# r's first scaling, the weight halves and the last level's mask copy moved in a fused attention and MLP kernel

## The diff under test

- VectorE runs `first_r` (and `first_k`) in the order of TensorE's jobs: `first_r` comes behind level 5's scaling and ahead of levels 3 and 1.
- The scores of the last level (l = 5) are copied into aT by ScalarE, in two plain copies of the 32x32 blocks that hold them (the whole block lies under the mask), behind the copies of r's turn; VectorE no longer takes that level.
- w_sg's turn is read by one ScalarE copy into a float32 tile that lies over the low half; high and low halves of w_sg are made from SBUF in slots 15 to 19. The halves of w_in go to slots 2 to 6, those of w_out to slots 20 and 21. On VectorE the low halves of slots below 12 run ahead of the slot's other jobs.
- TensorE's waits follow.

```diff
--- before.py
+++ after.py
@@ -68,7 +68,7 @@
         if slot % 2 == 0:
             jobs = [("kt", a - 3), ("w", a + 1), ("wm", a - 3), ("sg", a - 2), ("k", a + 1), ("sy", a - 3)]
         else:
-            jobs = [("r", a + 1), ("y", a - 3)]
+            jobs = [("r", a + 1), ("last", a - 2), ("y", a - 3)]
         jobs = [job for job in jobs if 0 <= job[1] < (C if job[0] == "sg" else NP)]
         return jobs + EARLY_DENSE.get(slot, [])
 
@@ -81,8 +81,13 @@
     turn_at = {job: n for n, job in enumerate(TURNS)}
     LEVEL_JOBS = [job for slot in range(SLOTS) for job in level_jobs(slot)]
 
+    TAKEN = [job for job in LEVEL_JOBS if job[1] < LEVELS - 1]
+
     def level_at(q, l):
         return LEVEL_JOBS.index((q, l))
+
+    def taken_at(q, l):
+        return TAKEN.index((q, l)) + 1
 
     DVE_R = 3
     RING = 3
@@ -91,8 +96,8 @@
     R_SCALES = [(0, 0)]
     for slot in range(SLOTS):
         K_SCALES += [(q, l) for q, l in level_jobs(slot) if l] + [(q, 0) for kind, q, *_ in side_jobs(slot) if kind == "k"]
+        R_SCALES += [(q, 0) for kind, q, *_ in side_jobs(slot) if kind == "r"]
         R_SCALES += [(q, l) for q, l in level_jobs(slot) if 0 < l < DVE_R]
-        R_SCALES += [(q, 0) for kind, q, *_ in side_jobs(slot) if kind == "r"]
     POOL_SCALES = [(q, l) for q, l in LEVEL_JOBS if l >= DVE_R]
 
     def k_at(q, l):
@@ -114,13 +119,17 @@
     def join_at(q, l):
         return JOINS.index((q, l)) + 1
 
-    SPLITS = {2: ("in", 0), 3: ("in", 1), 4: ("in", 2), 5: ("in", 3), 6: ("in", 4), 7: ("in", 5),
-              15: ("out", 0), 16: ("out", 1), 17: ("out", 2)}
-    LOW_SLOTS = [3, 4, 5, 6, 7, 8, 20, 20, 21]
-    PIECES = len(SPLITS)
+    HIGH_SLOTS = {("in", 0): 2, ("in", 1): 2, ("in", 2): 3, ("in", 3): 4, ("in", 4): 4, ("in", 5): 5,
+                  ("sg", 0): 15, ("sg", 1): 16, ("sg", 2): 16, ("sg", 3): 17, ("sg", 4): 17, ("sg", 5): 18,
+                  ("out", 0): 20, ("out", 1): 20, ("out", 2): 21}
+    LOW_SLOTS = {("in", 0): 3, ("in", 1): 3, ("in", 2): 4, ("in", 3): 5, ("in", 4): 5, ("in", 5): 6,
+                 ("sg", 0): 16, ("sg", 1): 17, ("sg", 2): 17, ("sg", 3): 18, ("sg", 4): 18, ("sg", 5): 19,
+                 ("out", 0): 21, ("out", 1): 21, ("out", 2): 21}
+    PIECE_LIST = list(HIGH_SLOTS)
+    PIECES = len(PIECE_LIST)
 
     def split_at(kind):
-        return max(n + 1 for n, piece in enumerate(SPLITS.values()) if piece[0] == kind)
+        return max(n + 1 for n, piece in enumerate(PIECE_LIST) if piece[0] == kind)
 
     def segments(q):
         found = []
@@ -169,6 +178,7 @@
         A_sg = W1 + 2 * IN
         wsg_h = at("wsg_h", [P, C, S], F32R, A_sg)
         wsg_l = at("wsg_l", [P, C, S], F32R, A_sg + SG)
+        wsg_f = at("wsg_f", [P, C, S], F32, A_sg + SG)
         A_out = A_sg + 2 * SG
         wout_h = at("wout_h", [P, FT, DM], F32R, A_out)
         wout_l = at("wout_l", [P, FT, DM], F32R, A_out + OUT)
@@ -314,7 +324,6 @@
         scores = sem("scores")
         k_even_out = sem("k_even_out")
         r_odd_out = sem("r_odd_out")
-        sg_low = sem("sg_low")
         k_scaled = sem("k_scaled")
         r_scaled_dve = sem("r_scaled_dve")
         r_scaled_pool = sem("r_scaled_pool")
@@ -324,6 +333,7 @@
         first_states = sem("first_states")
         states_laid = sem("states_laid")
         masked = sem("masked")
+        last_taken = sem("last_taken")
         increments = sem("increments")
         states = sem("states")
         mixed = sem("mixed")
@@ -401,6 +411,8 @@
             if kind == "in":
                 m, c = n // 2, slice(n % 2 * FH, (n % 2 + 1) * FH)
                 return win_l[:, m, c], win_raw[:, m, c], win_h[:, m, c]
+            if kind == "sg":
+                return wsg_l[:, n, :], wsg_f[:, n, :], wsg_h[:, n, :]
             return [t.ap().rearrange("p f d -> p (f d)")[:, n * FH:(n + 1) * FH] for t in (wout_l, wout_raw, wout_h)]
 
         def bank(kind, b, x):
@@ -651,7 +663,7 @@
                     nc.scalar.copy(ktok[:, :, :].rearrange("p (b c) x -> p b c x", b=2),
                                    src[:, :, 0:3 * ROWS].rearrange("p b (c x) -> p b c x", c=3)).then_inc(copied, 1)
                 else:
-                    nc.scalar.copy(wsg_h[:, :, q * P:(q + 1) * P].rearrange("p (b j) t -> p b j t", b=2),
+                    nc.scalar.copy(wsg_f[:, :, q * P:(q + 1) * P].rearrange("p (b j) t -> p b j t", b=2),
                                    src[:, :, 0:HF].rearrange("p b (j t) -> p b j t", j=3)).then_inc(copied, 1)
 
             for job in FIRST_TURNS:
@@ -665,6 +677,15 @@
                     act.wait_ge(states, q)
                 nc.scalar.copy(wm[0:ROWS, :, :], blocks(q, CH)[:, 0:SCAN].unsqueeze(1).broadcast_to([ROWS, D, SCAN])
                                ).then_inc(wm_spread, 1)
+
+            def take_last(q):
+
+                act.wait_ge(scores, level_at(q, LEVELS - 1) + 1)
+                act.wait_ge(masked, taken_at(q, LEVELS - 2))
+                for lo in (0, CH):
+                    ins = nc.scalar.copy(aT[q % 4][lo:lo + 32, :, :, 32:CH].rearrange("p c x t -> p (c x) t"),
+                                         old[lo:lo + 32, 0:HF].rearrange("p (m t) -> p m t", t=32))
+                ins.then_inc(last_taken, 1)
 
             def lay_states(q):
 
@@ -767,6 +788,15 @@
                         act.wait_ge(o_made, b * C)
                     nc.scalar.activation(ee[:, j, :], src[:, 0:DM], ACT.Sigmoid).then_inc(r_gate, 1)
 
+            def high_half(piece):
+                kind, n = piece
+                _, raw, hi = halves(piece)
+                if kind == "sg":
+                    act.wait_ge(copied, turn_at[("sg", C - 1)] + 1)
+                else:
+                    act.wait_ge(win_in if kind == "in" else wout_in, 16)
+                nc.scalar.copy(hi, raw).then_inc(w_high, 1)
+
             for slot in range(SLOTS):
                 for job in act_jobs(slot):
                     if job[0] == "y":
@@ -777,6 +807,8 @@
                         gelu_u(0, job[2])
                     elif job[0] == "wm":
                         spread_products(job[1])
+                    elif job[0] == "last":
+                        take_last(job[1])
                     elif job[0] == "sy":
                         lay_states(job[1])
                     else:
@@ -792,11 +824,9 @@
                 if slot == 19:
                     for j in range(C):
                         high_vn(0, j)
-                if slot in SPLITS:
-                    kind, n = SPLITS[slot]
-                    _, raw, hi = halves((kind, n))
-                    act.wait_ge(win_in if kind == "in" else wout_in, 16)
-                    nc.scalar.copy(hi, raw).then_inc(w_high, 1)
+                for piece in PIECE_LIST:
+                    if HIGH_SLOTS[piece] == slot:
+                        high_half(piece)
 
             for m in range(MT):
                 high_x(1, m)
@@ -884,7 +914,7 @@
                         mask_first[:, 0:CH].unsqueeze(1).unsqueeze(1).broadcast_to([P, 2, C, CH]),
                         young[:, :, 0:HF].rearrange("p b (m t) -> p b m t", t=CH))
                 else:
-                    dve.wait_ge(masked, level_at(q, l - 1) + 1)
+                    dve.wait_ge(masked, taken_at(q, l - 1))
                     if q == 0:
                         dve.wait_ge(mask_halved, 2)
                     ins = nc.vector.copy_predicated(
@@ -914,18 +944,9 @@
                     in1=ybanks[0:ROWS, 1, 0:D], op0=ALU.mult, op1=ALU.add).then_inc(states, 1)
 
             def low_half(n):
-                lo, raw, hi = halves(list(SPLITS.values())[n])
+                lo, raw, hi = halves(PIECE_LIST[n])
                 dve.wait_ge(w_high, n + 1)
                 nc.vector.tensor_tensor(lo, raw, hi.bitcast(F32), ALU.subtract).then_inc(w_low, 1)
-
-            def low_sg(n):
-
-                dve.wait_ge(copied, turn_at[("sg", n)] + 1)
-                c = slice(n * P, (n + 1) * P)
-                nc.vector.tensor_tensor(wsg_l[:, :, c].rearrange("p (b j) t -> p b j t", b=2),
-                                        turn[:, :, 0:HF].rearrange("p b (j t) -> p b j t", j=3),
-                                        wsg_h[:, :, c].bitcast(F32).rearrange("p (b j) t -> p b j t", b=2),
-                                        ALU.subtract).then_inc(sg_low, 1)
 
             def low_x(b, m):
                 dve.wait_ge(x_high, b * MT + m + 1)
@@ -1042,6 +1063,9 @@
             first_k(0)
             first_r(0)
             for slot in range(SLOTS):
+                for n, piece in enumerate(PIECE_LIST):
+                    if LOW_SLOTS[piece] == slot and slot < 2 * LEVELS:
+                        low_half(n)
                 for job in pe_jobs(slot):
                     if job[0] == "level":
                         q, l = job[1:]
@@ -1049,21 +1073,20 @@
                             scale_k(q, l)
                         if 0 < l < DVE_R:
                             scale_r(q, l)
-                        take_level(q, l)
```

(33 more changed lines are left out.)

## The program it belongs to

```python
# B=2, H=8, S=768, D=48
for t in range(S):                                     # 1: attention
    cur = einsum('bhd,bhe->bhde', u[None] * kt, vt)
    y[:, :, t] = einsum('bhd,bhde->bhe', rt, state + cur)
    state = wt[:, :, :, None] * state + einsum('bhd,bhe->bhde', kt, vt)
x = y.transpose(0, 2, 1, 3).reshape(B, S, 384)
h = gelu_tanh(x @ w_in); u, v = halves(h)              # 2: w_in [384,1024]
v_n = (v - mean(v)) / sqrt(var(v) + 1e-6) * g_ln
v_s = einsum('ts,bsd->btd', w_sg, v_n) + b_sg          #    w_sg [768,768]
x = x + (u * v_s) @ w_out                              #    w_out [512,384]
xk = mu_k * x + (1 - mu_k) * x_prev; xr = mu_r * x + (1 - mu_r) * x_prev
out = sigmoid(xr @ w_r) * (relu(xk @ w_k)**2 @ w_v)    # 3
```

## Baseline

| | |
|---|---|
| time, median of 3 runs | 423.65 us (422.62 to 425.02) |
| the profiled execution: its time, its span | 422.52 us, 420.8 us |
| PE busy | 368.8 us, 88% |
| PEld busy | 347.9 us, 83% |
| DVE busy | 260.1 us, 62% |
| ACT busy | 182.2 us, 43% |
| POOL busy | 125.0 us, 30% |
| granted TensorE clock, mean | 0.938 |

### Profiler output for the unedited kernel

How to read it: one execution, slowest core, us unless ns; L and a number is a source line. 1 busy time by engine, 2 the same in 40 slices (tenths; PEclk the granted TensorE clock), 3 DMA queues, 4 the chain that set the end, 5 groups by cost and what they waited for, 6 DMA issues and landing times.

```text
span 420.8 us, 9110 instructions
## 1 busy us (share of the span) xinstructions
PE 368.8 (88%) x3836; PEld 347.9 (83%) x3836; DVE 260.1 (62%) x380; ACT 182.2 (43%) x312; POOL 125.0 (30%) x141
## 2 busy tenths in 40 slices
PE   4656758879697899949999999999999999999997
PEld 3445647667596787849998999999999999999996
DVE  6467889797979983571645535998796311764011
ACT  3644627364554544543312406626783800565100
POOL 5936535271625732100000000520970000473000
PEclk9887869698888999959999999999999999999999
DMA  7997281716202101100100000305000011000011
GB/s 133 195 259 156 48 202 47 162 50 113 58 4 58 31 3 30 30 2 20 47 2 0 0 2 4 147 0 176 33 2 0 2 37 58 19 2 0 19 39 56
DMA packets 58840, 23.59 MB, mean 56 GB/s; under 512 B 52912, under 2 KB 56368, under 8 KB 58800
## 3 DMA queue, kind: packets, MB, share of 16 engines
q1 hardware_dynamic: 58800, 23.02, 22.1%
HBM read 18.29 MB, written 2.36 MB: 49 GB/s over the span
## 4 chain that ended last, share of the span: by engine, by line
PE 78%; issue 8%; ACT 6%; DVE 5%; SPq 1%; DMA 1%; POOL 0%; DVEq 0%; ACTq 0%; POOLq 0%
PE ps L1201 20%; PE ps L1202 19%; PE ps L1203 19%; PE ps L1192 4%; PE ps L1124 4%; PE ps L1188 3%; PE ps L1146 3%; PE ps L1134 2%; DVE kT L863 1%; PE ps L1157 1%; ACT ktok L651 1%; DVE sc L908 1%; PE ps L1129 1%; ACT rU L630 1%; ACT r L633 1%
## 5 line engine op out<-in xcount | busy, mean ns | idle before, releaser
L565 POOL TENSOR_TENSOR r<-r,wb 112x768 f32<-112x768 f32 x24 | 42.2, 1762 | 83.1 <-PE ps L1192 82.4
L613 POOL TENSOR_TENSOR sq_f<-sq_f 128x384 f32<-128x384 f32 x32 | 33.8, 1071 | 74.9 <-ACT sq_f L753 74.8
L863 DVE TENSOR_TENSOR kT<-kT,wb 112x384 f32<-112x384 f32 x40 | 37.9, 949 | 19.0 <-PE ps L1192 18.9
L1192 PE MATMUL ps<-r,kT 112*64 112x64 f32 x960 | 38.9, 238 | 7.1 <-DVE kT L863 4.3
L1192 PEld LDWEIGHTS ps<-r,kT 112*64 112x64 f32 x960 | 34.5, 150 | 12.7 <-issue 6.8
L1039 DVE TENSOR_TENSOR ot<-ps,ee 128x384 f32<-128x384 f32 x12 | 6.7, 558 | 54.6 <-PE ps L1203 54.6
L1024 DVE TENSOR_TENSOR sq_l<-sq_f,sq_h 128x384 fp32r<-128x384 f32 x32 | 27.7, 864 | 10.4 <-ACT sq_h L758 10.4
L1203 PE MATMUL ps<-xk_h,wk_l 128*128 128x384 f32 x96 | 32.2, 335 | 0.0
L1202 PE MATMUL ps<-xk_l,wk_h 128*128 128x384 f32 x96 | 32.2, 335 | 0.0
L1201 PE MATMUL ps<-xk_h,wk_h 128*128 128x384 f32 x96 | 32.2, 335 | 0.0
L1201 PE MATMUL ps<-wv_h,sq_h 128*128 128x384 f32 x96 | 32.1, 334 | 0.0
(11 more groups left out here) (146 smaller groups left out, 971.2 us busy)
## 6 DMA issues: line engine op xcount, KB each, us to landing
tok_w<-in_w_dram SPq DMA_DIRECT2D x16, 144.0 KB, 3.2
tok_k<-in_k_dram SPq DMA_DIRECT2D x16, 144.0 KB, 3.2
tok_r<-in_r_dram SPq DMA_DIRECT2D x16, 144.0 KB, 3.2
sgn<-in_moe_w_sg_dram SPq DMA_DIRECT2D x6, 384.0 KB, 3.9
vt<-in_v_dram SPq DMA_DIRECT2D x32, 72.0 KB, 2.6
out_dram<-ot SPq DMA_DIRECT2D x12, 192.0 KB, 1.9
xT<-yT SPq DMA_DIRECT2D x12, 144.0 KB, 2.6
win_raw<-in_moe_w_in_dram SPq DMA_DIRECT2D x1, 1536.0 KB, 7.5
```

The costliest lines, as they stand in the source:

```text
L565: nc.gpsimd.tensor_tensor(t, t, pair_of(h, 0, q).unsqueeze(1).unsqueeze(3).broadcast_to([ROWS, 2, S // (2 * h), h]), ALU.mult).then_inc(r_ ...
L613: nc.gpsimd.tensor_tensor(t, t, t, ALU.mult).then_inc(k_sq, 1)
L863: nc.vector.tensor_tensor(t, t, pair_of(h, 1, q).unsqueeze(2).broadcast_to([ROWS, S // (2 * h), h]), ALU.mult).then_inc(k_scaled, 1)
L1192: ins = nc.tensor.matmul(level_bank(l)[CHUNK[g], c * CH:(c + 1) * CH].rearrange("p (x t) -> p x t", x=2), kT[q % 4][0:ROWS, s], right2(r2[ ...
```

## Expected

The prediction took the slowest loop among PE, DVE and ACT handing over banks to set 19 us between pairs; 423.65 - 9.4 (loop gains) + 3.2 (norm, slot 15) + 1.5 (other losses) = 418.95, predicted 419.0 us, range 414.5 to 423.5.

## Timing with the edit

The kernel now needs 4.6% less time.

The kernel after took 404.7 us (median of 4 runs, 404.02 to 405.24) against 424.33 us (4 runs) for the kernel before on the same chip: ratio 0.9539, 95% interval 0.9499 to 0.958. That is 19.6 us less; the prediction had 4.7 us less and a range down to 414.5. The profiled spans are 420.8 and 403.4 us, and what follows divides those 17.4 us.

A forecast was written before the change was run, and what follows sets the result against it.

The forecast's parts named there:

- a term of 1.5 us: Whole kernel: 1.5 us charged for halves ahead of ktok, a lower PE clock after longer idle time, and the next limit.
- r's scaling holds w's turn, and moving it frees the turn: Before w's turn: PE waits 3.28 us for banks released by VectorE's scaling of r, ending at 113.70; the change advances it.
- ScalarE holds w's turn next, 2.1 us earlier: After the change ScalarE's copies hold w's turn, which could start near 111.7 instead of 113.8.
- Level 1's scaling of r ends later, at 113.0, so that a period gains about 2.0 us: Level 1's scaling, needed by level 2, moves from 111.82 to about 113.0, behind w's turn; a full period gains about 2.0 us.
- The gain of a period is the wait that goes: Loop periods: removed waiting counted as gain, 1.9, 1.2 and 2.1 us in slots 8, 10 and 12.
- Nothing in slot 14: Slot 14, after the gains of slots 8, 10 and 12: no gain counted.
- Slots up to 6, 1.7 us each in slots 4 and 6: Early loop: a gain of 1.7 us counted in each of slots 4 and 6, from the same wait, 3.46 us there.
- The stretch of the norm loses 3 us: Norm: w_sg halves and last-level copies delay statistics and the gelu's table load, about 3 us later, plus 0.2 in slot 15.

## Afterwards

### Why the prediction had the direction and missed the size

The main cause: VectorE scales r's turn earlier, and with less other work in its loop, and this cut TensorE's idle time there far enough that its clock no longer fell. The kernel before stood idle 3.3 us ahead of w's turn in slot 12 and then did 4.4 us of work at a granted clock of 0.50; the kernel after runs the loop from level 0 of slot 6 to level 0 of slot 14 at 1.00. In three periods of the loop that gave 6.6 us of PE's busy time beside 6.8 us of idle time. The forecast counted idle time only and had no term for a clock that comes back; it even charged something (within a term of 1.5 us) for a lower clock.

- **r's scaling holds w's turn, and moving it frees the turn: right.** The move alone, put into the kernel before, took the time from 423.2 to 410.5 us.
- **ScalarE holds w's turn next, 2.1 us earlier: right.** From the start of VectorE's scan in slot 11 (103.33 before, 90.89 after), w's turn began after 10.5 us before the change and was forecast after 8.4; it began after 8.1 (99.02 - 90.89). TensorE waited 1.5 us ahead of level 4, which comes before it, for ScalarE's copies of the last level.
- **Level 1's scaling of r ends later, at 113.0, so that a period gains about 2.0 us: wrong.** From the scan's start it was forecast to end after 9.7 us; it ended after 7.2. Before the change it took 2.27 us, from 109.55, while GpSimd's own scaling of r ran from 109.41 to 111.0; after it takes 0.95 us, and GpSimd's starts 0.5 us behind its end (98.54). The forecast carried the 2.27 us over as if they belonged to the instruction. The two scalings of kT ahead of it shrank as well, from 1.45 and 1.38 us to 0.64 and 0.77, so only about half of the 2.5 us (9.7 less 7.2) is r's own. And it holds for slot 12, not for the loop: in slots 8 and 10 VectorE had started first and its scaling of r took 0.95 us before the change too. The Trainium skill's page "GPSIMD Engine Reference", Specifications, says that GpSimd shares its SBUF interfaces with VectorE and contends with VectorE instructions that have two SBUF inputs. The traces agree where VectorE started second (2.27 against 0.95 us); where GpSimd started second, with the last level back on VectorE, it was GpSimd's that grew (1.92 against 1.52 us).
- **The gain of a period is the wait that goes: the step that failed most.** Forecast 5.2 us for slots 8, 10 and 12 (and 0.8 us spread over the loop for k's turn); measured 13.4 us for those three periods. Of that 6.8 us is idle time; the other half, 6.6 us, is the same 934 or so matmuls at the higher clock. That it is the idle time that costs the clock was shown apart from the rest: with 14 matmuls of the identity put into TensorE's pause of the kernel before, and nothing moved, the clock stayed 1.00, PE's own work in the period from slot 8 to 10 fell from 15.25 to 12.76 us, and the kernel became 6.6 us faster although it did more; with 10, three periods took 51.6 instead of 56.7 us. How short a pause must be is not shown: with r's scaling put back behind all levels in the kernel after, the same pauses of 1.5 and 0.9 us were followed by w's transposes in 0.84 us in one period and in 1.50 in the next. The Trainium skill's page "TensorE: Matmul & The Clock Gate", What's actually happening, has a clock gate that goes by how busy the engine has been, with an idle level at half the busy one. The traces agree: 0.50 behind the 3.3 us pause, 1.00 where it was filled.
- **Nothing in slot 14: wrong.** Its period went from 16.3 to 13.7 us, 1.4 of that in PE's busy time.
- **Slots up to 6, 1.7 us each in slots 4 and 6: right in sum, by luck.** Level 0 of slot 6 came 3.2 us earlier. But level 0 of slot 4 came 0.45 us later (42.56 and 43.01): w's turn began 1.1 us earlier there, and a new pause of 2.1 us followed ahead of level 2. All of the gain came in the period to slot 6 (18.9 to 15.2 us).
- **The stretch of the norm loses 3 us, and 1.5 more go to weight halves ahead of the copy of kT's turn, to a lower clock and to the next limit: the place right, the size too much.** From level 0 of slot 14 on, the statistics began 2.9 us later and the table load 2.4; to the end the kernel lost 1.9 us (286.3 to 288.2). PE's busy time is the same 273.8 us in both, so nothing went to a lower clock.

The spans add up: 3.2 + 13.4 + 2.6 - 1.9 = 17.3, with 17.4 us measured.

The parts of the change overlap. r's scaling moved alone gave 12.8 us; all the rest without it gave 9.2 us; both 19.6 us; and both without the last level's move 19.9 us. So the gain is that of r's scaling and of the rest on VectorE (the weight halves and the place of k's first scaling), and the last level's move to ScalarE adds nothing that can be told. How the 9.2 us divide between these and the last level was not run.

### What to carry to other kernels

When TensorE's pause in a loop is followed by matmuls at half clock, price the pause with them: compare the busy time of the stretch at 0.50 with the same instructions at 1.00, and add the difference to what the shorter pause gives. Here it doubled the gain of three periods. The difference comes back only if the clock stays up, and a shorter pause alone did not ensure that. And before carrying an instruction's duration into a new order, look at what the other engines did beside it; the same scaling took 0.95 or 2.27 us within one kernel.

### What the runs showed of the hardware that was not expected

- Extra matmuls can pay: 3.3 us of useless work in each of five pauses made the kernel 6.6 us faster (416.66 against 423.23 us).
- The same code ran in periods of 15.71 and 17.32 us in one execution, at granted clocks of 0.98 and 0.85, behind pauses of the same length (the kernel after with r's scaling put back behind all levels).
- The two plain copies of the last level on 32 partitions of 384 values took 0.95 us together on ScalarE (96.45 in the kernel after), nearly what two copies of 48 partitions of 384 took (1.03).
